# Attention scores two units ahead, and layer 1's 256-token chunk taken first

### What does this kernel compute?

```python
# q, k, v: (4, 8, 576, 64); tau 0.02
scores = 0.125 * (q @ k.transpose(0, 1, 3, 2))
thresh = scores.max(-1, keepdims=True) - tau
scores = where(scores >= thresh, scores, -1e9)
attn = softmax(scores)                          # exp, then divided by its row sum + 1e-9
x = (attn @ v).transpose(0, 2, 1, 3).reshape(2304, 512)

h = x @ moe_w_in                                # layer 1: (512, 2048), then (2048, 512)
x = (h * clip(h + 3, 0, 6) / 6) @ moe_w_out

h = x @ moe2_w_in                               # layer 2: the same shapes
out = (h - tanh(h)) @ moe2_w_out
```

### Which lines change?

In attention the scores of the first two units are formed before the loop, and each step then forms those of the unit two ahead. The steps at which ScalarE rounds q, k, the weight halves and the first tokens move, and so do GpSimd's matching subtractions and the load of the next q and k. Layer 1 takes tokens 0 to 255 as its first chunk and then four wide chunks; layer 2 keeps its order. The first chunk needs two rounded operands in place of seven and no sums on GpSimd. Its first half group is put before the last unit's transposes, and slot 0, now 1 MB, is requested in the last pair.

```diff
-HI_STEPS = (3, 6)
-X_HI_STEPS = (1, 8)
+HI_STEPS = (1, 5)
+X_HI_STEP = 0
+LEAD = 2
-Q_STEP, K_STEP = {3: 2, 7: 3}, {0: 1, 5: 2}
+Q_STEP, K_STEP = {2: 2, 6: 3}, {3: 2, 7: 3}
...
+        def wide(chunk):
+            return 0 < chunk < 2 * CHUNKS - 1
         def is_full(q):
-            return place(q)[2] < FULL
+            return wide(place(q)[1])
...
         def chunk_tokens(chunk):
-            c = chunk % CHUNKS
-            return slice(WIDE * c, WIDE * c + (WIDE if c < FULL else HALF_T))
+            at = WIDE * (chunk % CHUNKS) - (HALF_T if 0 < chunk < CHUNKS else 0)
+            return slice(at, at + (WIDE if wide(chunk) else HALF_T))
...
 # sync: load_x of layer 2, load_slot, pair
-                    sp.wait_ge(y_stored, 16 * (chunk - CHUNKS + 1))
+                    sp.wait_ge(y_stored, 16 * min(CHUNKS, chunk - CHUNKS + 2))
-                    sp.wait_ge(a_stored, 16 * (1 if q == 0 else HALVES + q - 2))
+                    sp.wait_ge(a_stored, 16 * (2 if q == 0 else HALVES + q - 2))
+                if last:
+                    load_slot(0)
+                if not last:
+                    load_qk(2 * i + 2, 0)
                 if not first:
                     sp.wait_ge(o_ready, UNITS * i)
                 load_v(2 * i + 1, 1)
                 if not last:
-                    load_qk(2 * i + 2, 0)
                     load_qk(2 * i + 3, 1)
...
             pairs(sp, pair)
-            load_slot(0)
             load_slot(1)
             store_half(0, PAIRS - 1, slot[:, 2, :, 0:4, :])
             store_x(PAIRS - 1, 1)
             load_slot(2)
...
 # gpsimd: pair
                 k_lo(2 * i + 1, 1)
+                sum_pair(pool, i, raw, 2 * (i - par))
                 if not first:
                     normalize(i - 1, 1 - par)
-                sum_pair(pool, i, raw, 2 * (i - par))
-                if not last:
-                    pool.wait_ge(k_ready, 2 * i + 2)
-                    if not first:
-                        pool.wait_ge(o_normed, i)
-                    pool.wait_ge(s_summed, 2 * i + 2)
-                    q_lo(2 * i + 2, 0)
-                    pool.wait_ge(q_ready, 2 * i + 3)
                 split_half(i, raw, lo, hi, 0)
                 if not last:
+                    pool.wait_ge(a_lo_done, 2 * i + 1)
+                    q_lo(2 * i + 2, 0)
                     k_lo(2 * i + 2, 0)
...
-                if x_pair in (0, 1):
-                    sum_x(2 * x_pair)
-                    sum_x(2 * x_pair + 1)
-                for n in {2: (0, 1), 3: (2, 3), 4: (4, 5, 6)}.get(x_pair, ()):
-                    split_x(n)
+                if x_pair in (1, 2):
+                    split_x(x_pair - 1)
...
 # tensor
             score(0, 0)
+            score(1, 0)
...
-                        if part == "S" and not (last and w == STEPS - 1):
-                            nxt = UNITS * i + w + 1
-                            if w + 1 in (TAIL_UNIT, UNITS):
-                                n = 1 if w + 1 == TAIL_UNIT else 2
+                        if part == "S" and not (last and w >= STEPS - LEAD):
+                            if w + LEAD in (TAIL_UNIT, UNITS):
+                                n = 1 if w + LEAD == TAIL_UNIT else 2
                                 pe.wait_ge(q_ready, 2 * i + n + 1)
                                 pe.wait_ge(k_ready, 2 * i + n + 1)
-                            if not (first and w == 0):
-                                pe.wait_ge(s_taken, nxt - 1)
-                            if w + 1 < UNITS:
-                                score(w + 1, par)
+                            pe.wait_ge(s_taken, UNITS * i + w + LEAD - 1)
+                            if w + LEAD < UNITS:
+                                score(w + LEAD, par)
                             else:
-                                score(0, 1 - par)
+                                score(w + LEAD - UNITS, 1 - par)
...
             n = UNITS * PAIRS
+            hidden(0, 0)
             pe.wait_ge(o_taken, n - 2)
...
             times_v(UNITS - 1, (UNITS * PAIRS - 1) % 2, EPILOGUE_UNIT)
-            for k in range(4):
-                product(0, k)
+            hidden(0, 1)
             pe.wait_ge(o_taken, n - 1)
             pe.wait_ge(o_normed, PAIRS)
             turn_o(1, EPILOGUE_ROWS)
-            for k in range(4, 7):
-                product(0, k)
```

More of the change, by code:

```diff
@@ L216, in program @@
         for chunk in range(2 * CHUNKS):
-            full, layer = chunk % CHUNKS < FULL, chunk // CHUNKS
+            full, layer = wide(chunk), chunk // CHUNKS
             tokens = WIDE if full else HALF_T
@@ L226, in chunk_tokens, with y_width @@
         def chunk_tokens(chunk):
-            c = chunk % CHUNKS
-            return slice(WIDE * c, WIDE * c + (WIDE if c < FULL else HALF_T))
+            at = WIDE * (chunk % CHUNKS) - (HALF_T if 0 < chunk < CHUNKS else 0)
+            return slice(at, at + (WIDE if wide(chunk) else HALF_T))
+        def y_width(chunk):
+            return D if chunk >= CHUNKS or wide(chunk) else HALF_T
         def x_parts(chunk):
@@ L254, in x_source, with x_at @@
         def x_source(chunk, n):
-            if chunk % CHUNKS == FULL:
+            if not wide(chunk):
                 return quarter(n, 0)
             return quarter(*QUARTER[n]) if n in QUARTER else t_of(n)
+        def x_at(chunk):
+            return T4 if chunk == 0 else 0
         def x_free(eng, chunk, n):
[L260 to L266, removed]
+            if chunk > 1:
+                eng.wait_ge(h_ready, H_BASE[GROUPS * chunk - 1] + n + 1)
+            elif chunk == 1 and n >= x_at(0):
+                eng.wait_ge(h_ready, H_BASE[GROUPS])
         def x_operands(chunk, early):
-            if chunk % CHUNKS == FULL:
+            if not wide(chunk):
                 return range(2) if early else ()
@@ L432, in load_slot @@
                     sp.wait_ge(h_ready, H_BASE[q - 2])
-                if c < FULL:
+                if is_full(q):
                     sp.dma_start(slot[:, q % 3, :, 0:4, :].bitcast(F32), ws[layer][2 * p + 1]
@@ L561, in _ @@
             q_lo(1, 1)
[L563 to L571, removed]
             def split_x(n):
                 pool.wait_ge(x_hi_done, n + 1)
-                pool.tensor_tensor(folded(x_ops[:, n, 1, :]), x_source(0, n),
-                                   folded(x_ops[:, n, 0, :]).bitcast(F32), ALU.subtract).then_inc(x_lo_done, 1)
+                pool.tensor_tensor(folded(x_ops[:, x_at(0) + n, 1, :]), x_source(0, n),
+                                   folded(x_ops[:, x_at(0) + n, 0, :]).bitcast(F32), ALU.subtract).then_inc(x_lo_done, 1)
             def split_half(half, raw, low, high, n):
@@ L687, in bank_free @@
                     pe.wait_ge(summed, SUM_BASE[q] + C22)
-                elif q == 0:
-                    if k == 0:
-                        pe.wait_ge(s_taken, UNITS * PAIRS)
                 elif not is_full(q - 1):
@@ L721, in hidden @@
                     pe.wait_ge(g_ready, G_BASE[q - 2] + part + 1)
+                elif chunk == 0:
+                    pe.wait_ge(s_taken, UNITS * PAIRS)
                 elif p == 1:
@@ L728, in hidden @@
                 bank = plain_bank(q, part)
-                passes = [(a, b, kb, wp, xp) for a, b in (((3, 0), (2, 1)) if part == 0 else ((0, 0), (1, 1)))
+                at = x_at(chunk)
+                passes = [(a, at + b, kb, wp, xp) for a, b in (((3, 0), (2, 1)) if part == 0 else ((0, 0), (1, 1)))
                           for kb in range(2) for wp, xp in ((0, 0), (0, 1), (1, 0))]
@@ L747, in contract @@
                 first, end = (p, part) == (0, 0), (p, part) == (GROUPS - 1, 1)
-                width = WIDE if c < FULL else HALF_T
+                width = WIDE if is_full(q) else HALF_T
                 for b in range(Y_BLOCKS[chunk]):
@@ L896, in pair @@
                     q_head = Q_STEP.get(w) if not last else None
-                    k_head = K_STEP.get(w) if not (last and K_STEP.get(w) == 2) else None
+                    k_head = K_STEP.get(w) if not last else None
+                    if first and w == 0:
+                        k_hi(1, 1)
                     if w == X_STEP and not first:
@@ L913, in pair @@
                         round_half(i, par == 0, slot[:, 1 + par, 0, 0:4, :], n, 2)
[L914 to L917, removed]
+                    if w == X_HI_STEP and isinstance(i, int) and i - (PAIRS - PEELED) in (1, 2):
+                        round_x(0, i - (PAIRS - PEELED) - 1)
             def round_x(chunk, n):
-                if chunk % CHUNKS < FULL and n not in QUARTER:
+                if wide(chunk) and n not in QUARTER:
                     act.wait_ge(t_summed, T_BASE[chunk] + {T1: 1, T2: 2, T3: 3, T4: 4}[n])
@@ L924, in round_x @@
                 x_free(act, chunk, n)
-                act.activation(folded(x_ops[:, n, 0, :]), x_source(chunk, n), ACT.Copy).then_inc(x_hi_done, 1)
```

(15 more changed lines are left out.)

### What did one profiled run look like?

The page is one execution under the profiler, slowest core; times in us unless marked ns, Lnnn a source line. Parts: engine busy times, 40 slices in busy tenths (PEclk is TensorE's granted clock), DMA queues, the critical chain, the costliest instruction groups (busy, mean ns, idle before and its releaser), DMA issues.

```text
span 1157.9 us, 21473 instructions
## 1 busy us (share of the span) xinstructions
PE 1128.1 (97%) x7776; PEld 1038.6 (90%) x7776; DVE 645.3 (56%) x1436; ACT 554.9 (48%) x1009; POOL 506.0 (44%) x416
## 2 busy tenths in 40 slices
PE   7999999999998999999999999999999999999998
PEld 6999999999998898888888888988888989898987
DVE  5998998998886336436436333373452453443321
ACT  5777777777775325334334334452342332332232
POOL 3765766667786335435425435222212222221221
PEclk9999999999998999999999999999999999999999
DMA  3354464465356776766766774896456555554352
GB/s 111 102 180 139 131 191 141 133 191 181 119 170 246 273 265 245 270 250 245 280 246 238 270 255 157 313 340 247 153 203 228 184 188 211 191 211 168 131 199 75
DMA packets 86869, 233.50 MB, mean 202 GB/s; under 512 B 10240, under 2 KB 18432, under 8 KB 84736
## 3 DMA queue, kind: packets, MB, share of 16 engines
q1 hardware_dynamic: 86784, 232.37, 57.9%
HBM read 184.63 MB, written 47.71 MB: 201 GB/s over the span
## 4 chain that ended last, share of the span: by engine, by line
PE 87%; DVE 7%; issue 2%; DMA 1%; ACT 1%; POOL 0%; SPq 0%; DVEq 0%; ACTq 0%; POOLq 0%
PE h_ps L708 26%; PE y_ps L759 17%; PE y_ps L755 16%; PE turned L673 10%; PE turned L642 7%; PE scores L663 6%; DVE probs L1052 5%; PE h_ps L732 4%; DVE x_ops L1136 1%; DMA q_raw<-qT_dram 1%; DVE probs L1037 1%; DMA wout_raw<-w_out_dram 0%; POOL g_lo L621 0%; ACT expo L855 0%; DVE wout_lo L1148 0%
## 5 line engine op out<-in xcount | busy, mean ns | idle before, releaser
L621 POOL TENSOR_TENSOR g_lo<-g,g_hi 128x512 fp32r<-128x512 f32 (+1 forms) x160 | 186.6, 1187 | 510.8 <-ACT g_hi L960 510.8
L708 PEld LDWEIGHTS h_ps<-x_ops,slot 128*128 128x128 f32 x2688 | 340.7, 192 | 15.4 <-DVE x_ops L1136 2.0
L708 PE MATMUL h_ps<-x_ops,slot 128*128 128x256 f32 x2688 | 345.1, 284 | 2.9 <-DVE g L1122 1.4
L673 PE MATMUL turned<-v_nat,probsT 128*128 128x65 f32 (+1 forms) x1440 | 181.3, 274 | 0.0
L673 PEld LDWEIGHTS turned<-v_nat,probsT 128*128 128x128 f32 x1440 | 175.5, 195 | 0.5
L1052 DVE SCALAR_TENSOR_TENSOR probs<-probs,thresh,expo 128x576 f32<-128x576 f32 x144 | 161.8, 1123 | 5.5 <-ACT expo L855 4.4
L855 ACT ACTIVATE expo<-probs,neg_max 128x576 f32<-128x576 f32 x144 | 111.2, 772 | 77.9 <-DVE probs L1052 74.3
L1037 DVE TENSOR_SCALAR_CACHE_REDUCE probs<-scores,consts 128x576 f32<-128x576 f32 x144 | 117.1, 813 | 33.8 <-PE scores L663 31.3
L642 PE MATMUL turned<-ident,probs 128*128 128x128 f32 x720 | 108.5, 282 | 13.1 <-DVE probs L1052 10.0
L755 PE MATMUL y_ps<-g_hi,wout_hi 128*128 128x512 f32 (+1 forms) x320 | 119.4, 373 | 0.7 <-POOL g_lo L621 0.7
L755 PE MATMUL y_ps<-g_hi,wout_lo 128*128 128x512 f32 (+1 forms) x320 | 119.2, 373 | 0.0
(11 more groups left out here) (82 smaller groups left out, 1584.0 us busy)
## 6 DMA issues: line engine op xcount, KB each, us to landing
slot<-ws SPq DMA_DIRECT2D x80, 1024.0 KB, 5.4
slot<-ws SPq DMA_DIRECT2D x64, 768.0 KB, 7.5
ws<-slot SPq DMA_DIRECT2D x16, 1024.0 KB, 5.9
ws<-prep SPq DMA_DIRECT2D x16, 1024.0 KB, 9.8
k_raw<-kT_dram SPq DMA_DIRECT2D x64, 144.0 KB, 2.9
w_block<-w_in_dram SPq DMA_DIRECT2D x32, 256.0 KB, 5.8
v_nat<-v_dram SPq DMA_DIRECT2D x32, 162.5 KB, 2.6
q_raw<-qT_dram SPq DMA_DIRECT2D x32, 144.0 KB, 3.2
```

The costliest lines, as they stand in the source:

```text
L621: pool.tensor_tensor(g_lo[:, q % 2, fi, 0:width], g[:, fi, 0:width], g_hi[:, q % 2, fi, 0:width].bitcast(F32), ALU.subtract).then_inc(g_lo ...
L673: last = pe.matmul(slot[:, BANK + OCOL:BANK + OCOL + width], probsT[:, side, j * P:(j + 1) * P], values(j), start=(j == 0), stop=(j == QB ...
L708: last = pe.matmul(h_ps[:, bank, 0:HALF_T], slot[:, q % 3, wp, a, kb * P:(kb + 1) * P], x_ops[:, b, xp, kb * HALF_T:(kb + 1) * HALF_T], st ...
```

### What were the times without the change?

| | |
|---|---|
| Time, median of 3 | 1157.19 us (1153.59 to 1158.9) |
| The profiled execution: its time, its span | 1160.04 us, 1157.9 us |
| Busy over the span | TensorE 1128.1 us (97%), VectorE 645.3, ScalarE 554.9, GpSimd 506.0 |
| 100 to 140 us (attention) | TensorE 38.97 of 40 us, VectorE 35.64, ScalarE 29.74, GpSimd 25.00; DMA 158 GB/s |
| 340 to 380 us (end of attention) | TensorE 35.96 of 40 us, granted clock 0.87; DMA 209 GB/s |
| 380 to 400 us (start of layer 1) | TensorE 19.35 of 20 us, granted clock 1.00; DMA 320 GB/s |
| 740 to 780 us (end of the 256-token chunk, start of layer 2) | TensorE 37.41 of 40 us, granted clock 1.00; DMA 320 GB/s |

### What was expected?

VectorE and TensorE were taken to set attention's pace together, with TensorE's 20.9 us per pair the bound after the change. Gains of 14 and 3 us less a 5 us stall made 12 us, giving 1145 us, range 1134 to 1156.

### Faster or slower?

New time over old: 0.9929, so faster.

The changed kernel takes 1149.49 us (median of 10, 1144.03 to 1153.08) against 1156.96 us (median of 10): ratio 0.9929, 95% interval 0.9912 to 0.9946, so 0.7% or about 8 us faster. The profiled execution is the shortest of the ten (1144.03 us, span 1142.2 us) and its span lies 15.7 us under that of the profiled one of before (1157.9); about half of that is chance, since the medians differ by 7.5 us.

The account below looks back on a forecast made before the run.

Parts of the forecast that it names:

- three terms: Whole kernel: 14 us gained in attention, perhaps 3 from the chunk order, 5 lost waiting for slot 2.
- scores two units ahead: Attention: takes the score wait off VectorE, gaining 0.9 us per head pair, 14 us over 16 pairs.
- the chunk order as a whole: First chunk and layer 2 preparation: perhaps 3 us gained, against a 5 us stall for slot 2.
- TensorE's 20.9 us is then the bound: Attention: a head pair of nine units needs about 20.9 us of TensorE, which would then set the pace.
- the gap: Attention: 1.4 us per pair between 22.3 us taken and TensorE's 20.9; 0.9 counted as gained, stretched masks leaving some.
- The stall of 5 us for slot 2: After attention: slot 2 requested 6.7 us after the values, landing in 5.4, with about 7.5 us of TensorE work.
- a first chunk bound by DMA: Layer 1's first chunk: DMA saturates, costing 10 us and more, attention gains only 5; 1163 us, chance of slower 0.11.

### Why the prediction came out near, with its terms wrong

The forecast was 1145 us, 12 us faster; measured were 1149.49 us and about 8 us. The direction and the range held. The sum was made of three terms, and each of them was mis-sized: scores two units ahead by about 11 us too much, the chunk order as a whole by about 7.5 us too little. That the two cancelled down to 4 us is luck.

**Forming scores two units ahead, forecast at 14 us, is worth about 3.** With that alone the kernel took 1152.08 us, 0.23% under the kernel before (0.02% to 0.44%). The first half of the argument held: VectorE's wait for scores fell from 23.2 to 1.7 us. The step that failed is the one that turned this into time: "TensorE's 20.9 us is then the bound, and GpSimd-stretched masks leave some of the gap". They leave most of it. A pair takes 21.8 us where the forecast had 21.4, and scores two units ahead alone take only 0.14 us off a pair, 0.2 to 0.3 together with the chunk order. The gap was also smaller than reckoned: a pair took 22.06 us by the starts of its masks, not the 22.3 that came from counting 113 units in 280 us. What TensorE mostly waits for in these pairs is masks, 13.4 us before and 11.4 after over 280 us, and forming scores early does not make a mask shorter.

The timeline of the changed kernel shows one such mask and one undisturbed:

```profile
346.38 1.28 POOL L564 TENSOR_TENSOR wout_lo<-w_raw,wout_hi 128x512 fp32r<-128x512 f32 x1
...
346.67 1.61 DVE L1040 SCALAR_TENSOR_TENSOR probs<-probs,thresh,expo 128x576 f32<-128x576 f32 x1
...
350.42 0.82 DVE L1040 SCALAR_TENSOR_TENSOR probs<-probs,thresh,expo 128x576 f32<-128x576 f32 x1 [0.55 <-ACT expo L843]
```

The mask that starts inside GpSimd's subtraction (346.38 to 347.66) takes 1.61 us, which is the rest of that operation and some 0.6 more; the next with GpSimd idle takes 0.82. VectorE's copy of the scores, which reads PSUM and one column, averages 811 ns in the change and 814 before. The Trainium skill, "SBUF — State Buffer", section "Who interferes with whom", says that a VectorE instruction with two SBUF inputs contends with a GpSimd instruction that reads SBUF, and that the later one blocks until the other ends; these rows agree in the main, for the mask (1.61 and 0.82 us, where blocking to the end of the subtraction and a whole mask after it would make 1.81) and for the copy (811 ns). That GpSimd is the cause was tested: with its subtractions for the low parts of q, k and the weight halves cut to 8 columns, masks averaged 885 ns in place of 1086, a pair took 21.1 us, TensorE's wait before the transposes fell from 13.9 to 2.0 us, and the kernel took 1134.90 us, 1.64% under the kernel before where the change is 0.71% under it. So the 20.9 us of TensorE per pair was a good estimate of the bound; the kernel is held off it by GpSimd.

**The chunk order, forecast to lose 2 us on balance (3 gained, 5 lost), gains about 5.5.** With it alone the kernel took 1150.15 us, 0.48% faster (0.30% to 0.66%). This is the main cause of the measured outcome. About half of it lies in attention, before layer 1 begins, and the rest goes with TensorE's clock:

- Pairs 12 to 14 fell from 67.4 to 66.1 us, because GpSimd no longer prepares seven operands for a wide first chunk; with as many operations given back to it they took 67.4 us again. The masks there got no shorter. TensorE had waited 0.42 us in each of these pairs for the low part of k, which GpSimd made after the token work, and that wait is gone.
- Pair 11 fell from 23.1 to 22.0 us: there 1 MB of tokens stood ahead of the next q in the queue, ScalarE waited 1.1 us for it and TensorE 0.8 us behind ScalarE; with 0.5 MB and the chunk order alone neither waited. That the one follows from the other is read from the trace.
- Executions of the kernel before more often ran with a lowered clock. In two profiles of it the clock fell after attention (0.50 from 370 to 375 us), in pair 11 (0.50 from 268 to 270) and at the passage to layer 2 (0.77 from 770 to 775), each time behind idle time of TensorE; in none of the five profiles with the new order did it fall there. Where the granted clock was 0.999 or more, the chunk order alone averaged 1150.2 us (10 of 12 executions) and the kernel before 1153.1 (7 of 23), 2.8 us apart and near the 2.4 us of the two items above. The other 2.7 us is an estimate from the mean granted clock, 0.9989 against 0.9966. With GpSimd's work given back the same reckoning leaves 1.0 us at the held clock (1151.0 against 1152.0), which is pair 11. Which of the removed waits keeps the clock up was not tested, and for the whole change, with a mean clock of 0.9975 at another time, this part was not measured by itself.

**The stall of 5 us for slot 2, the third weight buffer, was 1.0 us.** The forecast was 6.7 us from the last values to the request and 5.4 for the load, less 7.5 of work. Measured were 4.3 and 5.3 us, and TensorE ran out of work only 8.6 us after the values. The 6.7 us came from an execution in which TensorE's clock had just fallen; in another, at full clock, the kernel before took 5.8 us. The new order also puts 12 of layer 1's matmuls in that place and not 24, which was not tested by itself.

The danger that the forecast named, a first chunk bound by DMA, did not come either: between 380 and 400 us DMA moved 387 GB/s and TensorE was busy all 20 us. What the chunk costs at the start of layer 1 (4.0 idle us against 0.65, among them 1.3 us of waits for the next chunk's low parts) is about what the passage to layer 2 gains (2.6 us to none): from the last mask to the end the changed kernel takes 785.5 us, and a kernel with the old order whose clock did not fall there 785.2.

**Layer 1's first half group, placed in TensorE's last wait of attention, earns nothing.** With it put behind the values the kernel took 1147.10 us (ratio to the kernel before 0.9935 against 0.9929), no longer than with it ahead, and in its profile the clock after attention stayed up without it.

**The two profiles alone would have misled.** They differ by 15.7 us, the medians by 7.5. The kernel before, profiled again, took 2.9 us less in pair 0, 2.3 us more in pair 11 and 2.9 us less after the last mask, with nothing changed.

### What carries over to other kernels?

When two engines wait for each other, find what each wait is for before it is lifted: taking away VectorE's wait for scores moved that idle time to other waits, because TensorE was waiting for the mask and the mask's length was set by GpSimd. Work on GpSimd is not free where VectorE is 90% busy and the chain runs through its operations with two SBUF inputs: here cutting that work was worth about 11 us and scores two units ahead about 3. GpSimd's work can also cost through an operand that it makes late. Before a term is taken from one trace, look whether the rows it rests on ran at the full clock, and take a second profile of an unchanged kernel before a few microseconds in one place are given to a change. Compare the granted clocks of many executions too: a change can pay by how often the clock falls, which one profile of each kernel cannot show.

### What did the runs show of the hardware that was not expected?

TensorE's clock rises and falls at different moments in executions of one kernel. Of the kernel before, one execution ran five transposes of pair 0 in 1.33 and 1.27 us until about 20 us (0.71 us from 22 us on, at full clock), the other in 0.76 us from 11 us on. After attention the granted clock of the first was 0.50 from 370 to 375 us, after idle gaps of 1.1 and 1.3 us around the last masks; the other ran 20 value matmuls in 2.34 us at the same place, at 1.00, after the same gap of 1.3 us but without the one of 1.1 just ahead of it. In pair 11 and at the passage to layer 2 it was the other way: the second execution fell there, after waits of 1.5 and 2.1 us, and the first, with 0.8 and 1.4 us in the same places, did not. In each of these three places the execution that had idled longer is the one whose clock fell; no experiment here tells what decides.
